# The expert ranks and token lists of TensorE moved into both branches of an attention kernel

**Trace summary.** How to read it: one execution, slowest core, us unless ns; L and a number is a source line. 1 busy time by engine, 2 the same in 40 slices (tenths; PEclk the granted TensorE clock), 3 DMA queues, 4 the chain that set the end, 5 groups by cost and what they waited for, 6 DMA issues and landing times.

```text
span 732.3 us, 13314 instructions
## 1 busy us (share of the span) xinstructions
PE 716.6 (98%) x4866; PEld 672.7 (92%) x4866; DVE 595.6 (81%) x1161; ACT 385.5 (53%) x634; POOL 318.5 (44%) x323
## 2 busy tenths in 40 slices
PE   8999999999999999999999999999999999999996
PEld 5999997688888889999999999999999999999995
DVE  6777776999999886697887897979789788798954
ACT  4666675589888535344453462643445246254240
POOL 5577860218255500161643524445174253353456
PEclk9999999999999999999999999999999999999999
DMA  9779961799996110100110030030021012001022
GB/s 160 164 171 291 247 197 46 247 387 384 357 315 111 50 53 0 58 1 1 59 59 1 21 95 1 1 117 1 1 78 39 1 47 70 1 1 59 2 86 87
DMA packets 89690, 74.44 MB, mean 102 GB/s; under 512 B 52754, under 2 KB 66068, under 8 KB 89620
## 3 DMA queue, kind: packets, MB, share of 16 engines
q1 hardware_dynamic: 85620, 64.97, 30.1%
q0 software_dynamic: 3456, 8.43, 4.3%
q10 hardware_dynamic: 544, 0.13, 0.1%
HBM read 67.19 MB, written 6.33 MB: 100 GB/s over the span
## 4 chain that ended last, share of the span: by engine, by line
PE 77%; DVE 8%; POOL 5%; issue 4%; ACT 3%; DMA 0%; POOLq 0%; DVEq 0%; SPq 0%; ACTq 0%
PE ps L2632 20%; PE ps L2677 20%; PE ps L2460 12%; POOL slot_lo L1029 5%; PE ps L2600 4%; PE ps L2566 4%; PE ps L2284 3%; PE ps L2268 3%; PE ps L2283 2%; ACT slot_hi L1382 2%; PE ps L2224 1%; DVE shared L2113 1%; PE ps L2257 1%; PE ps L2302 1%; PE ps L2259 1%
## 5 line engine op out<-in xcount | busy, mean ns | idle before, releaser
L2632 PE MATMUL ps<-xs,w1s 128*128 128x384 f32 x1176 | 206.8, 335 | 1.1 <-ACT shared L1363 1.1
L1029 POOL TENSOR_TENSOR slot_lo<-shared,slot_hi 128x768 fp32r<-128x768 f32 x56 | 120.7, 2167 | 200.2 <-ACT slot_hi L1368 102.4
L2632 PEld LDWEIGHTS ps<-xs,w1s 128*128 128x128 f32 x1176 | 203.4, 188 | 1.8 <-ACT shared L1363 1.7
L2084 DVE SCALAR_TENSOR_TENSOR X<-ps,prn,X 128x256 f32<-128x256 f32 x294 | 129.2, 478 | 24.6 <-PE ps L2677 23.5
L2677 PE MATMUL ps<-w2h,slot_lo 128*128 128x256 f32 x588 | 120.0, 286 | 2.3 <-POOL slot_lo L1029 0.5
L2677 PE MATMUL ps<-w2h,slot_hi 128*128 128x256 f32 x588 | 118.5, 283 | 0.0
L2677 PEld LDWEIGHTS ps<-w2h,slot_lo 128*128 128x128 f32 x588 | 91.3, 191 | 5.6 <-POOL slot_lo L1029 5.6
L2677 PEld LDWEIGHTS ps<-w2h,slot_hi 128*128 128x128 f32 x588 | 91.9, 191 | 0.2
L1350 ACT ACTIVATE shared<-ps 128x384 f32<-128x384 f32 x28 | 13.7, 491 | 103.3 <-PE ps L2632 103.2
L1449 DVE TENSOR_TENSOR piece_lo<-ring,piece_hi 128x1024 fp32r<-128x1024 f32 x48 | 56.3, 1220 | 3.0 <-ACT piece_hi L1072 3.0
L1520 DVE CUSTOM_DVE_ANT_0 area<-ps,shared 128x256 f32<-128x256 f32 (+1 forms) x96 | 34.7, 399 | 20.7 <-PE ps L2259 16.3
(11 more groups left out here) (271 smaller groups left out, 1520.2 us busy)
## 6 DMA issues: line engine op xcount, KB each, us to landing
ring<-in_moe_w SPq DMA_DIRECT2D x24, 1024.0 KB, 14.0
raw<-in_moe_w SPq DMA_DIRECT2D x9, 1024.0 KB, 5.2
shared<-in_moe_w SPq DMA_DIRECT2D x8, 1024.0 KB, 15.3
raw<-in_moe_w SPq DMA_DIRECT2D x14, 512.0 KB, 3.6
X<-in_v SPq DMA_DIRECT2D x16, 192.0 KB, 4.3
ys_d<-X SPq DMA_DIRECT2D x8, 384.0 KB, 3.2
X<-in_k SPq DMA_DIRECT2D x14, 192.0 KB, 4.0
shared<-in_q SPq DMA_DIRECT2D x14, 192.0 KB, 4.1
```

The lines of the kernel that those rows point to most:

```text
L1029: pool.tensor_tensor(slot_lo[j][:, :, :], from_, slot_hi[j][:, :, :].bitcast(F32), ALU.subtract).then_inc(pool_lo, 1)
L2084: dve.scalar_tensor_tensor(X[:, t, d0:d0 + 256], ps[:, bank, c0:c0 + 256], p_, X[:, t, d0:d0 + 256], ALU.mult, ALU.add).then_inc(acc_done, 1)
L2632: mm = pe.matmul(out_, w1s[:, wp, WI[name], c, f * P:(f + 1) * P], xs[:, 3 * b:3 * b + 3, xp, XI[name], c, :], start=(not onto and x == 0 ...
```

**Timings so far.**

| what | value |
|---|---|
| median of 3 runs | 735.22 us (735.15 to 736.4) |
| the profiled execution's own time | 734.03 us |
| its span in the trace | 732.3 us |
| TensorE (PE) busy | 716.6 us, 98% |
| VectorE (DVE) busy | 595.6 us, 81% |
| ScalarE (ACT) busy | 385.5 us, 53% |
| GpSimd (POOL) busy | 318.5 us, 44% |
| chain that ended last | PE 77%, DVE 8%, POOL 5%, issue 4%, ACT 3% |

**Reference program.**

```python
def _moe_ref(x, w_skip, w_gate, w1, w2):          # x: 1536 x 512, 8 experts, F = 1024
    do_compute = x @ w_skip > 0
    logits = x[do_compute] @ w_gate
    e_idx = np.argmax(logits, axis=1)
    gate_w = probs[np.arange(len(xc)), e_idx]      # softmax of logits
    for e in range(E):
        mask = e_idx == e
        h = np.maximum(xc[mask] @ w1[e], 0.0)
        y[mask] = gate_w[mask, None] * (h @ w2[e])
    out[do_compute] = xc + y

def reference(...):
    attn_out = _attn_ref(...)                      # 2 x 8 x 768 x 64, window 96, 8 global keys
    x = attn_out.transpose(0, 2, 1, 3).reshape(1536, 512)
    x = _moe_ref(x, ...)
    return _moe2_ref(x, ...)                       # 4 experts, all tokens, weighted by probabilities
```

**Modification.** The ranks, the four unread matmuls behind them and the token lists become a function, `token_lists()`. It is called as the last thing in the Then branch, behind its eight unread matmuls, and as the last thing in the Else branch. Five unread matmuls are added at the end of the function. Outside the branch, two unread matmuls stand where there were twelve. The other engines' programs are as before.

```diff
+            def token_lists():
+                pe.wait_ge(oh_done, 1)
+                pe.matmul(ps[:, 3, 0:(NT + 1) * E], upper_b[:, :], oh_b.rearrange("p t e -> p (t e)"), start=True, stop=False)
+                for t in range(NT):
+                    n = NT - t
+                    mm = pe.matmul(ps[:, 3, (t + 1) * E:(NT + 1) * E].rearrange("p (t e) -> p t e", e=E), ones_b[:, :],
+                                   oh_b[:, t, :].unsqueeze(1).broadcast_to([P, n, E]), start=False, stop=(t == NT - 1))
+                mm.then_inc(rk_done, 1)
+
+                for x in range(4):
+                    pe.matmul(ps[:, 7, :].rearrange("p (a c) -> p a c", c=P), ones_b[:, :],
+                              ones_b[:, :].unsqueeze(1).broadcast_to([P, 4, P]), start=True, stop=True)
+
+                for t in range(NT):
+                    pe.wait_ge(one_done, t + 1)
+                    for x, ids in enumerate((oh_p, oh_t)):
+                        mm = pe.matmul(ps[:, 4, 0:E], onehot[:, t, :], ids[:, t, :], start=(t == 0 and x == 0), stop=(t == NT - 1 and x == 1))
+                mm.then_inc(tb_done, 1)
+                for x in range(5):
+                    pe.matmul(ps[:, 7, :], ones_b[:, :], onehot[:, 0:4, :], start=True, stop=True)
...
                 logits(NB - 1, 1)
                 unread(8)
+                token_lists()
             with pe.Else():
...
                 mm.then_inc(lg_done, 1)
-
-            pe.wait_ge(oh_done, 1)
...
-            mm.then_inc(tb_done, 1)
-
-
-
-            for x in range(12):
+                token_lists()
+
+
+
+
+            for x in range(2):
                 pe.matmul(ps[:, 7, :], ones_b[:, :], onehot[:, 0:4, :], start=True, stop=True)
             pe.wait_ge(og_done, 1)
```

**Effect.** Change in run time: +0.28%.

The change made the kernel slower: 737.29 us median of 20 runs (735.08 to 739.13) against 735.25 us for the kernel before (734.18 to 736.4, 20 runs). The ratio is 1.0028, with a 95% interval of 1.002 to 1.0035, so about 2.0 us were lost where 0.8 us had been forecast as gain. The profiled execution took 736.21 us, its span is 734.5 us.

What follows compares the result with a forecast made beforehand. The prediction took a relay between VectorE and TensorE to bound the kernel around the change, not either engine's work. Removing 0.80 us of branch exit gave 735.22 - 0.80 = 734.4 us, between 733.4 and 735.7.

Steps and rivals of the forecast that it cites:

- The 0.85 us between the one-hot and the first rank is the exit from the branch, and goes when the ranks stand inside: Between VectorE's one-hot and TensorE's first rank matmul: leaving the branch costs 0.85 us, then 0.05 us, removing 0.80 us.
- The exit moves behind the lists and hides behind VectorE's gate work, at 0.85 to 1.2 us: Behind lists and five unread matmuls: exit and two unread end at 131.4 to 131.7, before gate values at 131.82.
- Nothing else follows from where the exit lands: Code behind the exit's new place, behind the lists: the sum, 735.22 - 0.80 us, has no term for it.
- strongest way to the other side: Exit's new place: over 2 us, code behind fetched too, gates' matmuls late, about 736.2 us; slower by over 0.2%: 0.07.
- Fewer unread matmuls (whose results nobody reads) are worth nothing, since TensorE waits for the gates anyway: Ahead of the gates' matmuls: seven unread matmuls in place of twelve gain nothing, as TensorE already waits there.
- Downstream keeps most of what it is given: In the next 155 us TensorE waits only 0.6 and 0.4 us in all, so most of the 0.80 us should last.

**Why the prediction was wrong.**

The kernel went from 735.25 to 737.29 us (ratio 1.0028, interval 1.002 to 1.0035), and the main cause is a wait for TensorE's own code, which by my reading comes in blocks of 16 KB on the DMA queue q8: behind the branch's exit, which now stands behind the lists, TensorE ran 18 matmuls and stood still for 1.41 us (134.31 to 135.72) ahead of the first expert's transposes, with no wait that the profile shows, and went on 2.2 us after a load of q8 had begun (133.5). I read this as the end of the block of code that the exit had landed in. With the very same executed instructions, and only the never executed Else branch 92 instructions shorter, that gap was 0.03 us and the kernel took 734.14 us (ratio 0.9992, 0.998 to 1.0003). With 184 instructions added to the Else branch of the kernel before, its exit had as much code ahead of its landing place as in the changed kernel; TensorE stopped again after 18 matmuls, for 1.57 us, and the kernel took 736.75 us (1.0026).

Point by point:

- *The 0.85 us between the one-hot and the first rank is the exit from the branch, and goes when the ranks stand inside.* Right. It is 0.05 us in the changed kernel, and with the shorter Else branch the gates' matmuls start 6.40 us after the one-hot in place of 7.20: the 0.80 us forecast.
- *The exit moves behind the lists and hides behind VectorE's gate work, at 0.85 to 1.2 us.* Right only for its first load of code. The exit's load begins at 129.3, while TensorE is still in the lists, and the first matmul behind it comes 2.4 us later with the shorter Else branch (2.8 us in the changed kernel), which is in time for the gate values. I had sized the exit at 0.85 to 1.2 us, since I took the part of it that the chain showed for all of it; the other 1.5 us had been hidden behind the eight unread matmuls.
- *Nothing else follows from where the exit lands.* This is the step that failed: the sum put the code behind the exit at nothing, and it cost 1.41 us. The second load of q8 began 3.1 us after the exit's in the kernel before and 4.2 us in the changed kernel. Before, ranks, four unread matmuls, lists and twelve unread matmuls ran through behind the exit without a stop. In the changed kernel TensorE stopped after 18 matmuls. The prediction had named as its strongest way to the other side that "code behind it must be fetched too", with 736.2 us, and gave slower by over 0.2% only 7 in 100. The fetch was that one, its place was not: it was to hold up the gates' matmuls, and it came behind them, while the gates' matmuls were 0.31 us late by the clock.
- *Fewer unread matmuls (whose results nobody reads) are worth nothing, since TensorE waits for the gates anyway.* Wrong as reasoned: they can keep TensorE's clock at 2.4 GHz. Taking two more of them away, with the Else branch short, left the start of the gates where it was (132.60) and cost 2.3 us: the granted clock fell to 0.50 until between 141 and 142 us, and four of the experts' matmuls took 2.05 us in place of 1.17. In the changed kernel's profile the clock was half from about 129.6 to 133.0, and the five unread matmuls took 2.15 us; but it fell when they had only just begun, so what seven in place of twelve cost in the change itself was not measured.
- *Downstream keeps most of what it is given.* Borne out in size: the second mixture's matmuls began 1.5 us later in the profile after than with the shorter Else branch (238.0 and 236.5 us), for 1.75 us at the transposes. One term was missing: of the 0.80 us gained at the gates with the shorter Else branch, 0.55 us were left at the first expert's matmuls (8.99 us after the one-hot in place of 9.54), since the transposes then waited 0.52 us for the gather of the first expert's tokens.

The sum. In the profiles the changed kernel gained 0.80 us ahead of the ranks, lost 0.31 us to the clock before the gates and 1.41 us to the code load, and about 0.26 us more up to the first expert's matmuls, since the transposes no longer overlapped with what stood before them. These start 1.18 us later (10.72 us after the one-hot in place of 9.54), and the 2.0 us of the medians are 0.8 us more. Two things are on record for that rest, and neither is shown to be it. The first is the clock. The runs' mean granted clock was 0.9948 over the 20 runs after and 0.9968 over 27 runs of before. A deficit of 0.0020 over 735 us is 1.5 us of lost full clock at most. The kernel with the shorter Else branch and without the two unread matmuls had a mean clock 0.0042 below the one that had the two, 3.1 us at most, and paid 2.3 us. At that rate, three quarters, 1.5 us would be 1.1 us, of which the profiled run had paid 0.3 us. This is an estimate, and the rate was not the same everywhere. The second is the long second mixture: its main matmuls took from 302.5 to 708.9 us in the profile of before, 304.0 to 711.1 us after, and 302.5 to 707.9 us with the shorter Else branch. That is 0.7 us more and 1.0 us less than before, at full clock and with no stop for code. What made it is open, and with one profile of each kernel it may be no more than how executions differ.

Why the clock was lower on average in the changed kernel is open too. With the longer Else branch it fell behind the stop for code, and without the two unread matmuls it fell behind idle time; but in the changed kernel's profile it fell 4.7 us ahead of the gap, behind the lists, whose matmuls have 8 columns. With the shorter Else branch the mean clock was 0.9965.

The Trainium skill ("TensorE: Matmul & The Clock Gate", Part 1: The HAM clock gate) has a gate that passes half of the pulses or all, by how busy TensorE has been. The runs here agree as far as they go: only 0.50 and 1.00 hold over whole stretches, and the three falls came behind idle time (1.57 us of stop; the idle time ahead of the gates) or behind the thin matmuls of the lists, though in the profiles of before and of the shorter Else branch the same lists were followed by no fall.

Left open: the two causes were not fully separated, as no profile had the code gap and a full clock. That TensorE's code comes in blocks, and that the stop is the end of one, is inferred from the loads and from the place of the two stops. That the move alone makes the kernel faster than before (0.9992) isn't shown either, since its interval reaches 1.0003; the profile shows the 0.80 us.

**What to carry to other kernels.**

In this kernel a jump cost by where it landed: twice TensorE stopped a second time behind it, in the midst of straight code and with no wait in the profile, and with 92 instructions less in front it did not. Look for "issue" gaps on TensorE near a branch, compare them with the instruction loads of the DMA view, and try the same work with the branch that isn't taken longer or shorter before judging a change that moves code. That a wait ends later than the unread matmuls in front of it doesn't make them free to remove; look at the granted clock behind them, and at the clocks of many runs and not of one profile.

**What the runs showed of the hardware.**

- Code that is never executed moved the kernel before by 1.6 us one way (184 instructions more, 735.13 to 736.75 us, same chip) and the changed kernel by 2.6 us the other (92 instructions fewer, by the ratios).
- From the start of a q8 load to the first matmul behind the exit or the stop passed 2.2 to 2.8 us: 2.4 us (123.9 to 126.31), 2.8 us (129.3 to 132.12, in part behind unread matmuls at half clock) and 2.2 us (133.5 to 135.72) in the two kernels, 2.5 us (127.8 to 130.30) with the longer Else branch. The loads took about 1 to 1.3 us of that on the DMA queue.
- Two unread matmuls of 128x512, 0.60 us with overlap, made the difference in the granted clock: with them 734.14 us and a mean clock of 0.9965 over 12 runs, without them 736.4 us and 0.9923.
- A stretch at half clock isn't bound to one length: it lasted about 3.4 us in the changed kernel and about 10 us without the two unread matmuls, the latter long after TensorE had become dense again.
